# Delta rule and two MLPs: two chain steps per stage, group 0 as four steps side by side, identity products in TensorE's waits

### What does this kernel compute?

```python
# q, k, v: (4, 8, 768, 48); beta: (4, 8, 768)
k_n = k / (norm(k) + 1e-6)
for t in range(768):
    y[t] = q[t] @ state
    state = state + beta[t] * outer(k_n[t], v[t] - k_n[t] @ state)
x = y rearranged to (3072, 384)
h = x @ w_in                  # (384, 2048)
g = h where h >= 1, 0 where h <= -1, else (h + 1)**2 / 4
x = g @ w_out                 # (2048, 384)
h = x @ w_in2
out = (h * clip(h + 3, 0, 6) / 6) @ w_out2
```

### What was edited?

Every stage of the chain now handles two steps (index q for t) with one wait and one eviction per product. Group 0's cross products are done for all eight steps at once, and its steps run as two rounds of four. The next group's cross products are computed in the stage before they are used. Group 1's chain begins only at the twelfth unit of tile 0 (a unit is one hidden or one project). Gram blocks are evicted into separate diagonal (KD) and off-diagonal (KO) tiles, so that one transpose fills Nb, and the transposed inverses go out in the order XH, TH and the rest. The first gate becomes the larger of h and a square, with three operations on ScalarE and one fewer on VectorE. While TensorE waits in group 0 it multiplies the identity by itself into ybank[1].

```diff
+LEAD = 12
+        def place(g, j):
+            first = 2 * NF * (g - 1)
+            if g == 1:
+                b = first + LEAD + 5 * j
+                return b, b, b + 1, b + 2, b + 3, b + 4
+            if j == 0:
+                return first - 1, first + 1, first + 2, first + 4, first + 5, first + 7
+            b = first + 8 * j
+            return b, b, b + 1, b + 3, b + 4, b + 6
...
+            def keep_busy(n):
+
+                for _ in range(n):
+                    e.matmul(ybank[1][:, 0:128], ident[:, :], ident[:, :], start=True, stop=True)
+
+            keep_busy(90)
+            first_cross_a()
+            keep_busy(8)
+            e.wait_ge(mt_raw, GQ)
+            first_cross_b()
+            keep_busy(8)
+            for q in range(0, GQ, 2):
+                for r in (q, q + 1):
+                    update_product(r)
+                gram_to(2 * GB + q, ybank[0])
+                for r in (q, q + 1):
+                    output_and_state(r)
+                gram_to(2 * GB + q + 1, ybank[0])
+                keep_busy(4)
+                if q + 2 < GQ:
+                    for r in (q + 2, q + 3):
+                        state_product(r)
+                for r in (q, q + 1):
+                    transpose_y(r)
+                keep_busy(8)
+            e.wait_ge(gram_sb, 3 * GB)
+            units_to(LEAD - 2)
+            cross_a(GQ, True)
+            units_to(LEAD)
+            cross_b(GQ)
             for g in range(1, NG):
...
+                    units_to(s0)
+                    state_product(q)
+                    units_to(kq)
+                    masked(q, Q, rows_of(q))
+                    units_to(gr)
+                    if g + 2 < NG:
+                        gram_to(GB * (g + 2) + j, Q)
+                    units_to(up)
+                    update_product(q)
+                    if q + 1 < NQ:
+                        cross_a(q + 1, False)
+                    units_to(st)
+                    output_and_state(q)
+                    if q + 1 < NQ:
+                        cross_b(q + 1)
+                    units_to(tr)
+                    transpose_y(q)
...
# ScalarE: gram_out and gate
-                e.activation(KK[n // GB % 2][:, 2 * NP * j:2 * NP * (j + 1), :],
-                             src[:, :].rearrange("p (u c) -> p u c", c=C), ACT.Copy).then_inc(gram_sb, 1)
+                for quad in range(4):
+                    a, c = HC * quad, HC * (quad % 2)
+                    e.activation(KD[a:a + HC, u, :], blocks[a:a + HC, :, c:c + HC], ACT.Copy)
+                for a in (HC, C + HC):
+                    m = e.activation(KO[g % 3][a:a + HC, u, :], blocks[a:a + HC, :, 0:HC], ACT.Copy)
+                m.then_inc(gram_sb, 1)
...
-                e.activation(ua[F % 2][:, :], hbank[F % 2][:, :], ACT.Relu, scale=0.5, bias=0.5)
-                e.activation(ub[F % 2][:, :], hbank[F % 2][:, :], ACT.Relu, scale=0.5, bias=-0.5).then_inc(u12_sb, 1)
+                u = ua[F % 2][:, :]
+                then(e.activation(u, hbank[F % 2][:, :], ACT.Relu, scale=-0.5, bias=0.5))
+                then(e.activation(u, u, ACT.Relu, scale=-1.0, bias=1.0))
+                e.activation(u, u, ACT.Square).then_inc(u_in, 1)
...
# VectorE: inversion and gate
-                if n < 4:
-                    a, c = 32 * n, HC * (n % 2)
-                    m = e.transpose(nb[a:a + 32], KK[g % 2][a:a + 32, :, c:c + HC].rearrange("p u j -> p j u"))
+                    e.transpose(nb, KD[:, :, :].rearrange("p u j -> p j u")).then_inc(nb_in, 1)
...
-                signal(e.scalar_tensor_tensor(gp[:, :], ua[i][:, :], 1.0, ua[i][:, :], ALU.min, ALU.mult))
...
-                signal(e.tensor_tensor(gf[i][:, :], gp[:, :], ub[i][:, :], ALU.add))
...
+                e.tensor_tensor(gf[i][:, :], ua[i][:, :], hbank[i][:, :], ALU.max).then_inc(gf_sb, 1)
+                fill(0.0)
...
+            for q in range(0, GQ, 2):
+                at0 = (0.30, 0.56)[q // 2]
+                for r in (0, 1):
+                    if q:
+                        fill_share(1, 0.47 + 0.05 * r)
+                        state_product(q + r)
+                for r in (0, 1):
+                    fill_share(1, at0 + 0.05 * r)
+                    state(q + r)
+                for r in (0, 1):
+                    fill_share(1, at0 + 0.10 + 0.03 * r)
+                    transposed(q + r)
```

More of the change, by code:

```diff
@@ L221, in store_pair, with units_to @@
                     .then_inc(pair_st[L % RING], 16)
+            at = [0]
+            def units_to(end):
+                while at[0] < end:
+                    kind, F = unit(at[0])
+                    if kind == "h" and F < NF:
+                        store_pair(F)
+                        if F + 2 < NF:
+                            load_w(F + 2)
+                    if F + RING >= NF:
+                        load_half(e, F + RING, 0 if kind == "h" else 1)
+                    at[0] += 1
             e.dma_start(ident[:, :], consts[:, 0:128]).then_inc(con_ld, 16)
@@ L227, in _ @@
             load_first_k(1)
-            for t in range(KCR):
-                load_chain(t)
+            load_chain(0)
             load_first_k(2)
+            load_chain(1)
             e.dma_start(x1_kq, chain_in[KCR * 128:SL * 128, 0:KQ].rearrange("(s p) c -> p s c", p=128))\
@@ L235, in _ @@
             load_w(1)
-            for t in range(KCR, SL + 2):
-                load_chain(t)
-            for g in range(1, NG):
[L239 to L253, removed]
+            load_gram(2 * GB)
+            load_gram(2 * GB + 1)
+            load_norm(2)
+            load_gram(2 * GB + 2)
+            load_gram(2 * GB + 3)
+            load_chain(2)
+            load_chain(3)
+            load_gram(2 * GB + 4)
+            load_gram(2 * GB + 5)
+            load_chain(4)
+            load_chain(5)
+            units_to(LEAD)
+            for g in range(1, NG):
+                for j in range(GQ):
+                    q = GQ * g + j
+                    s0, kq, gr, up, st, tr = place(g, j)
+                    if j == 0 and g + 2 < NG:
+                        load_norm(g + 2)
+                    units_to(gr)
+                    if q + 2 * GB + 2 < GB * NG:
+                        load_gram(q + 2 * GB + 2)
+                    units_to(st)
+                    if q + 2 < NQ:
+                        load_chain(q + 2)
+                    units_to(tr)
+            units_to(2 * NF * (NG - 1))
             load_w(NF)
@@ L293, in state_product @@
[L293 to L310, removed]
-                m.then_inc(f_mm, 1)
[L313 to L319, removed]
+            def gram_to(n, dst):
+                e.wait_ge(kg_ld[n % 2], 16 * ((n - 2 * GB) // 2 + 1))
+                take(dst)
+                gram(n, dst, kg[n % 2])
+                filled(dst, gram_sb, n + 1)
@@ new lines, in unit_of, with state_product @@
+            def unit_of(q, i, p):
+                return NP * ((2 * q + i) % SL) + p
+            def state_product(q):
+                e.wait_ge(kc_ld[q % 2], 16 * (q // 2 + 1))
+                e.wait_ge(s_sb, q - 1)
+                e.wait_ge(yt_sb, q if q >= GQ else q - 1)
+                e.wait_ge(x12_sb, q + 1)
+                P = rooms(q)[0]
+                for i in range(2):
+                    for p in range(NP):
+                        m = e.matmul(P[:, i, 2 * D * p:2 * D * (p + 1)],
+                                     kc[0:KR, 2 * (q % 2) + i, 128 * p:128 * p + 128],
+                                     Sst[0:KR, (2 * q + i) % B, 2 * D * p:2 * D * (p + 1)], start=p == 0, stop=True,
+                                     skip_group_check=True)
+                m.then_inc(st_mm, 1)
@@ new lines, in masked @@
+            def masked(q, dst, rows):
+                take(dst)
+                for i in range(2):
+                    for p in range(NP):
+                        for a, ck, cq in ((0, 0, C), (64, C, 0)):
+                            c, r = 2 * C * p, rows[i]
+                            o = C * (NP * i + p)
+                            m = e.matmul(dst[a:a + 64, o:o + C], r[a:a + D, c + ck:c + ck + C],
+                                         r[a:a + D, c + cq:c + cq + C], start=True, stop=True)
+                m.then_inc(kq_mm, 1)
+                filled(dst, mt_raw if q < GQ else mt_sb, q + 1)
@@ new lines, in rows_of, with first_cross_a @@
+            def rows_of(q):
+                return [kc[:, 2 * (q % 2) + i, :] for i in range(2)]
+            def first_cross_a():
+                e.wait_ge(xh_rdy, 1)
+                for q in range(GQ):
+                    for i in range(2):
+                        for p in range(NP):
+                            for a in (0, 64):
+                                u, o = unit_of(q, i, p), 128 * q + HC * p
+                                m = e.matmul(HB[a:a + HC, i, o:o + HC], KO[0][a + HC:a + C, u, :],
+                                             XH[0][a + HC:a + C, u, HC:C], start=True, stop=True)
```

(276 more changed lines are left out.)

691 lines of the change are left out of this document (263 added, 428 removed).

### What does the profiler show before the change?

How to read it: one execution, slowest core, us unless ns; L and a number is a source line. 1 busy time by engine, 2 the same in 40 slices (tenths; PEclk the granted TensorE clock), 3 DMA queues, 4 the chain that set the end, 5 groups by cost and what they waited for, 6 DMA issues and landing times. The chain is left out here.

```text
span 1160.1 us, 22232 instructions
## 1 busy us (share of the span) xinstructions
PE 1075.4 (93%) x9424; PEld 857.2 (74%) x9424; DVE 810.0 (70%) x1512; ACT 385.5 (33%) x882; POOL 131.4 (11%) x114
## 2 busy tenths in 40 slices
PE   6069989999999999999989999999999999999998
PEld 5057767677777777777767777788888888888886
DVE  7989799977897788778865549975454444445443
ACT  3033434333333333333333235343333323233322
POOL 1522232210001000100000005320000000000000
PEclk8555999989999999999989999999999999999999
DMA  6015455554455445544545547700000000000000
GB/s 259 0 49 197 167 180 183 180 212 146 149 155 192 142 147 153 189 146 151 156 126 156 154 139 260 242 28 1 28 1 1 28 1 28 1 28 1 28 1 28
DMA packets 43746, 128.51 MB, mean 111 GB/s; under 512 B 5632, under 2 KB 5760, under 8 KB 43648
## 3 DMA queue, kind: packets, MB, share of 16 engines
q1 hardware_dynamic: 43648, 127.09, 33.6%
HBM read 109.77 MB, written 17.30 MB: 110 GB/s over the span
## 5 line engine op out<-in xcount | busy, mean ns | idle before, releaser
L1063 DVE SCALAR_TENSOR_TENSOR gf<-ua,ub 128x512 f32<-128x512 f32 x96 | 66.5, 692 | 196.2 <-ACT ub L1021 196.2
L388 PE MATMUL ybank<-ghi,wpair 128*128 128x512 f32 x240 | 107.3, 447 | 4.8 <-DVE ghi L754 4.8
L372 PE MATMUL hbank<-xhi,wpair 128*128 128x512 f32 x240 | 106.2, 443 | 0.9 <-DVE xlo L740 0.9
L374 PE MATMUL hbank<-xhi,wpair 128*128 128x512 f32 x240 | 97.9, 408 | 0.0
L539 ACT ACTIVATE ua<-hbank 128x512 f32<-128x512 f32 x80 | 47.2, 591 | 150.6 <-PE hbank L374 150.6
L373 PE MATMUL hbank<-xlo,wpair 128*128 128x512 f32 x240 | 97.0, 404 | 0.0
L389 PE MATMUL ybank<-ghi,wpair 128*128 128x512 f32 x240 | 94.6, 394 | 0.0
L1068 DVE TENSOR_TENSOR glo<-gf,ghi 128x512 fp32r<-128x512 f32 x112 | 89.8, 802 | 3.9
L987 PE MATMUL ybank<-ghi,w2hi 128*128 128x512 f32 x216 | 84.1, 389 | 0.0
L988 PE MATMUL ybank<-ghi,w2lo 128*128 128x512 f32 x216 | 84.1, 389 | 0.0
L746 DVE SCALAR_TENSOR_TENSOR gp<-ua 128x512 f32<-128x512 f32 x80 | 58.9, 736 | 34.0 <-ACT ub L540 33.6
(11 more groups left out here) (182 smaller groups left out, 2460.1 us busy)
## 6 DMA issues: line engine op xcount, KB each, us to landing
wpair<-wsplit SPq DMA_DIRECT2D x160, 384.0 KB, 3.1
kc<-chain_in SPq DMA_DIRECT2D x48, 448.0 KB, 4.0
wraw<-w_mlp SPq DMA_DIRECT2D x32, 384.0 KB, 4.6
wsplit<-wpair SPq DMA_DIRECT2D x16, 768.0 KB, 4.1
kblk<-k_block SPq DMA_DIRECT2D x6, 768.0 KB, 7.0
out_t<-x SPq DMA_DIRECT2D x6, 768.0 KB, 3.3
kg<-gram_in SPq DMA_DIRECT2D x16, 256.0 KB, 4.7
x<-gram_in SPq DMA_DIRECT2D x2, 768.0 KB, 6.2
```

Of the source, the lines that this page charges most:

```text
L372: e.matmul(hbank[F % 2][:, :], wh[:, 0, c], xhi[x][:, k, :], start=k == 0, stop=False)
L374: m = e.matmul(hbank[F % 2][:, :], wl[:, 0, c], xhi[x][:, k, :], start=False, stop=k == KC - 1)
L388: e.matmul(ybank[k][:, :], wh[:, 1, c], ghi[F % 2][:, :], start=f == 0, stop=False)
L1063: e.scalar_tensor_tensor(gi[:, :], ua[i][:, :], 6.0, ub[i][:, :], ALU.min, ALU.mult)\
```

### What were the times without the change?

| what | value |
|---|---|
| time, median of 3 runs | 1160.21 us (1158.55 to 1163.09) |
| profiled execution, its span | 1161.85 us, 1160.1 us |
| first MLP matmul (start in hbank) | 113.9 us |
| granted clock of TensorE, mean over the span | 0.945 |
| TensorE busy, 30 to 40 us | 0.00 us of 10 |
| TensorE busy, 50 to 60 us | 1.27 us of 10 |
| VectorE busy, 150 to 280 us | 114.40 us of 130 |
| TensorE busy, 760 to 1160 us | 394.76 us of 400 |

### What was predicted before the run?

The prediction took VectorE as the limit before the first MLP matmul and TensorE as setting the time from 114 us on. Its terms summed as 1160 - 19 - 3 - 10 + 4 = 1132 us, range 1113 to 1149.

### Did it help?

The kernel now needs 2.6% less time.

The changed kernel took 1131.12 us (median of 4 runs, 1127.66 to 1131.81) beside 1161.65 us for the kernel before on the same chip: a ratio of 0.9735 with a 95% interval from 0.9704 to 0.9765, 30.5 us less. The profiled execution has a span of 1125.8 us and a mean granted clock of 0.976.

The account below looks back on a forecast made before the run.

Parts of the forecast that it names:

- 19 us of gain before the first MLP matmul: Stage before the MLP: fewer transposes and shorter VectorE work start the first MLP matmul near 95 us, 19 us sooner.
- 3 us on the clock at the start of the MLP: First 6 us of MLP work cost 3 us less if the identity products hold the clock up.
- 10 us on TensorE's waits in the interleaved tiles: Interleaved stage: TensorE's waits for inverses (7.8 us), ghi (4.8 us) and MT (4.4 us), all from VectorE, shrink; 10 us credited.
- 4 us lost again in tile 0: Tile 0: the rest of group 1's inversion arrives late at the twelfth unit and takes 4 us back.
- The gate: Interleaved stage: VectorE loses one gate operation per unit pair, and three transposes per group; 10 us credited for the stage.
- VectorE's work bounds group 0: Stage before the first MLP matmul: VectorE is the limit, and its remaining work puts that matmul near 95 us.
- the start of the chain: Group 0: the chain can start after one output transpose instead of four; their end is put at about 56 us, not 57.4.
- the gain must come from TensorE's idle time: Whole kernel: no chain or MLP matmul is taken away, so gain comes from TensorE's idle time, above all before 113.9 us.

### Why was the prediction right in its total and wrong in its parts?

The prediction was 1132 us, and 1131.12 us was measured. But its sum put 19 us of gain before the first MLP matmul, 3 us on the clock at the start of the MLP and 10 us on TensorE's waits in the interleaved tiles, with 4 us lost again in tile 0. The profile shows -1.9 us before the first MLP matmul, +14.0 in tile 0, -43.6 in tiles 1 to 4 and -2.8 us in the rest. Errors of 10 to 34 us cancelled, so the total came out right by luck.

**The main cause of the gain** lies in the four interleaved tiles after the first, 43.6 us. It has four parts, the first the largest.

- TensorE changes less often between MLP matmuls and chain products. Before, a tile had 40 groups of chain products between its MLP matmuls, after it has 16 to 21, mainly because each stage now does two steps: 159 - 75 = 84 fewer changes there and back in four tiles. A change has a price without any wait: equal small products put into the dense stage in 32, 16 and 8 groups per tile made the tile 107.0, 101.1 and 98.1 us long, 0.37 us per change, and the distances between matmul starts in the interleaved tiles give 0.29 us. What is left of the 43.6 us for this part is 19.5 us, or 0.23 us per change. It is less than 0.29 us because the joined groups still change between two kinds of products inside, about 0.12 us each time. The distances alone give nearly the same: 84 changes of 0.29 us less some 30 changes of kind of 0.12 us are 20.8 us.
- TensorE's idle time in these tiles fell from 16.1 to 5.3 us: 10.8 us. Waits for the inverses (7.8 us), for the masked products (3.3 us) and for a transfer of Gram rows (2.6 us) ended.
- The clock stayed up. Before, TensorE was at half clock for 20.4 us of these tiles, in four stretches, each beside one of those waits of 2.2 to 3.4 us; after, at no time. That is about 7.5 us, estimated from the distances between matmul starts at either clock. That the waits brought the clock down was read from where the stretches lie, and not tested.
- 192 chain products moved out of these tiles into group 0 and tile 0, 128 of the Gram and 64 of the cross products, worth about 5.8 us (in tile 1 of the kernel after 128 Gram products take 4.5 us and 128 cross products 2.5 us).

The first part was not measured in place by a run of its own: with some groups of the changed kernel split again, tiles 1 and 2 became 0.25 us longer per extra group and tiles 3 and 4 0.10 to 0.13 us, beside new waits.

**The gate is worth more than half of the net gain.** With the old gate of four VectorE operations put back, and all else changed, the kernel took 1148.82 us: 17.7 us more. In the profiled executions, which lie 21.0 us apart, tile 0 is 7.9 us longer and tiles 1 to 4 14.5 us, 8.4 us of the latter as visible idle time of TensorE. So it is one reason why the denser schedule runs nearly without waits, and this number overlaps with the parts above. The prediction had the gate right in kind and put it, with the transposes, at 10 us.

**The step that failed: that VectorE's work bounds group 0.** The prediction summed VectorE's operations after the first inversion and took their end, 95 us, for the start of the MLP; it was 112.0 us. It had the start of the chain about right (56 us, measured 54.94 us) and gave about 39 us from there to the first MLP matmul; that stretch took 57.0 us, and 56.4 us before the change. VectorE was busy for most of it, 49.53 of 57 us before, but busy isn't the same as limiting. With all of the next group's inversion (25.0 us of VectorE's busy time) taken out of the stage the MLP still started only 6.3 us sooner, at 105.7 us, with VectorE busy for 6.46 of the last 27 us and TensorE for 26.54. What runs there is a row of dependent products, evictions, state updates and a reload of the chain's rows, for which TensorE waited until 78.3 us in the changed kernel, and then the state products at half clock, 6.7 us for 32 records. Why four steps side by side didn't shorten that stretch stays open: its transfers are longer (a load of chain rows lands in 5.9 us instead of 4.0 us by the median), but nothing was run to price them.

**A second step that failed: that the gain must come from TensorE's idle time.** The 10 us that the prediction credited for waits in the interleaved tiles are close to the 10.8 us of idle time that tiles 1 to 4 lost. The other 33 us of their gain came out of time in which TensorE counted as busy: the changes, the half clock and the products moved away, as listed above. The prediction had no term for these.

**The identity products.** The prediction gave 3 us for the clock. They held the granted clock at 0.98 instead of 0.64 from 55 to 80 us, but leaving them out gave 1131.79 us against 1131.12 us: no difference that can be measured. They didn't fill the wait of 3.72 us for the transfer, and from 80 to 90 us the clock was at half in spite of them. The Trainium skill's page "TensorE: Matmul & The Clock Gate" (section "What's actually happening") says that the clock follows how busy the engine has recently been. The trace agrees: 0.50 from 40 to 50 us without them, when TensorE did nothing, and 1.00 in the same stretch with them.

**Tile 0.** The prediction gave back 4 us because the rest of group 1's inversion would come late; 14 us were lost, 12.4 us of it as idle time, and not for that reason: with the inversion done wholly in group 0, tile 0 took 136.0 us instead of 137.3 us. In its first twelve units (a unit is one hidden or one project) hardly any chain products stand between hidden and project, and TensorE waits 7 us for ghi and glo. In the last twenty units four stages stand five units apart instead of eight, and TensorE waits 5.5 us for the state's sum before a transpose, 2.3 us for xlo and 2.3 us for the masked products. That the spacing and the late start of the chain are the cause was read from these waits, and not tried with another spacing.

### What carries over to other kernels?

When small products of another kind are interleaved with a dense stream, count the changes: here one there and back cost 0.3 to 0.4 us of TensorE's time that no wait in the profile shows, and joining two steps halved them. Look at the granted clock beside each wait, too: here waits of 2.2 to 3.4 us came with 3.4 to 6.8 us at half clock, which counts as busy. An engine at 90% in a stage of dependent steps needn't be its limit: look for what would end the stage if that engine had nothing else to do. And a total that comes out right can hide two wrong parts, so compare the stages one by one.

### What did the hardware show beyond that?

"Busy" TensorE time is not the same work: from 280 to 400 us the kernel before showed 116.33 of 120 us busy, which looks like 3% to gain, while the tiles of that stretch became 8 to 10% shorter with as many products.

VectorE's subtraction for glo usually takes 0.69 us, but took 2.22 us beside a GpSimd subtraction that had begun 0.4 us before it (timeline of the kernel after):

```profile
147.56 2.08 POOL L1099 TENSOR_TENSOR wpair<-wraw,wpair 128x768 fp32r<-128x768 f32 x1 [3.42 <-ACT wpair L695]
147.96 2.22 DVE L967 TENSOR_TENSOR glo<-gf,ghi 128x512 fp32r<-128x512 f32 x1
```

It ended 0.54 us after the GpSimd operation. The Trainium skill's page "SBUF — State Buffer" (section "SBUF: two separate sides") says that VectorE and GpSimd share one pair of ports, which one holds for a whole operation while the other stands; this row agrees, and no run here tested it.
